# Pooled and local attention with a mish MLP: a new order of VectorE's and ScalarE's work in the steady blocks

## The diff under test

In the steady blocks all three helpers of TensorE now go by half slots. VectorE does, for each half slot, inverses, combine, maxima, split of x and pooled k, and at the end of each pair the split of g; before, the split of g came ahead of the split of x, the maxima and pooled k. ScalarE does a unit's exps at the burst's half slot plus 1, two half slots sooner than before, and rounds x before the mish that follows where it had stood behind. The inverses and GpSimd's normalizing go to the burst's half slot plus 2. TensorE's own order is left alone.

```diff
--- before.py
+++ after.py
@@ -56,7 +56,6 @@
 GB = 3
 EARLY_OUT = 3
 SOONER = 3
-TO_EXPS = 3
 TO_TURNS = 6
 
 EXP_TABLES = "natural_log_exp_and_others"
@@ -92,7 +91,8 @@
 
 SCORES_AT = {half_slot(n): n for n in range(2 * HP + 1, UNITS)}
 OUTPUTS_AT = {half_slot(n + 1): n for n in range(2 * HP, UNITS)}
-EXPS_AT = {(half_slot(n) + TO_EXPS) // 2: n for n in range(2 * HP, UNITS)}
+EXPS_AT = {max(half_slot(n) + 1, 2 * FT): n for n in range(2 * HP, UNITS)}
+INVERSES_AT = {max(half_slot(n) + 2, 2 * FT): n for n in range(2 * HP, UNITS)}
 TURNS_AT = {half_slot(n) + TO_TURNS: n for n in range(2 * HP, UNITS)}
 
 
@@ -538,15 +538,14 @@
                 pool_q(8)
                 normalize_band(7)
                 normalize_pooled(7)
-                for g in range(FT, FT * BLOCKS):
-                    if g in EXPS_AT:
-                        normalize_band(EXPS_AT[g])
-                        normalize_pooled(EXPS_AT[g])
-                    for h in (2 * g, 2 * g + 1):
-                        if h in TURNS_AT and TURNS_AT[h] + 1 < UNITS:
-                            pool_q(TURNS_AT[h] + 1)
-                        if h in OUTPUTS_AT and OUTPUTS_AT[h] < PAIRS:
-                            pool_v(OUTPUTS_AT[h])
+                for h in range(2 * FT, 2 * FT * BLOCKS):
+                    if h in INVERSES_AT:
+                        normalize_band(INVERSES_AT[h])
+                        normalize_pooled(INVERSES_AT[h])
+                    if h in TURNS_AT and TURNS_AT[h] + 1 < UNITS:
+                        pool_q(TURNS_AT[h] + 1)
+                    if h in OUTPUTS_AT and OUTPUTS_AT[h] < PAIRS:
+                        pool_v(OUTPUTS_AT[h])
 
             @block.tensor
             def _(pe):
@@ -1044,22 +1043,21 @@
                 split_x(7)
                 band_maxima(8)
                 pooled_maxima(8)
-                for g in range(FT, FT * BLOCKS):
-                    if g in EXPS_AT:
-                        band_inverses(EXPS_AT[g])
-                        pooled_inverses(EXPS_AT[g])
-                    for h in (2 * g, 2 * g + 1):
-                        if h in OUTPUTS_AT:
-                            combine(OUTPUTS_AT[h])
-                    split_g(g)
-                    for h in (2 * g, 2 * g + 1):
-                        if h in OUTPUTS_AT:
-                            split_x(OUTPUTS_AT[h])
-                        if h in SCORES_AT:
-                            band_maxima(SCORES_AT[h])
-                            pooled_maxima(SCORES_AT[h])
-                        if h in TURNS_AT and TURNS_AT[h] < PAIRS:
-                            pool_k(TURNS_AT[h])
+                for h in range(2 * FT, 2 * FT * BLOCKS):
+                    if h in INVERSES_AT:
+                        band_inverses(INVERSES_AT[h])
+                        pooled_inverses(INVERSES_AT[h])
+                    if h in OUTPUTS_AT:
+                        combine(OUTPUTS_AT[h])
+                    if h in SCORES_AT:
+                        band_maxima(SCORES_AT[h])
+                        pooled_maxima(SCORES_AT[h])
+                    if h in OUTPUTS_AT:
+                        split_x(OUTPUTS_AT[h])
+                    if h in TURNS_AT and TURNS_AT[h] < PAIRS:
+                        pool_k(TURNS_AT[h])
+                    if h % 2 == 1:
+                        split_g(h // 2)
 
             @block.scalar
             def _(act):
@@ -1257,28 +1255,22 @@
                 mish(15)
                 upsample(7)
                 round_x(7)
-                for g in range(FT, FT * BLOCKS):
-                    if g in EXPS_AT:
+                for h in range(2 * FT, 2 * FT * BLOCKS):
+                    if h in EXPS_AT:
                         act.preload_act_table_set(EXP_TABLES)
-                        band_exp(EXPS_AT[g])
-                        pooled_exp(EXPS_AT[g])
+                        band_exp(EXPS_AT[h])
+                        pooled_exp(EXPS_AT[h])
                         act.preload_act_table_set(MISH_TABLES)
-                    if 2 * g in TURNS_AT:
-                        copy_band(TURNS_AT[2 * g])
-                        copy_pooled(TURNS_AT[2 * g])
-                    if 2 * g in OUTPUTS_AT:
-                        upsample(OUTPUTS_AT[2 * g])
-                    mish(g)
-                    if 2 * g in OUTPUTS_AT:
-                        round_x(OUTPUTS_AT[2 * g])
-                    if 2 * g + 1 in TURNS_AT:
-                        copy_band(TURNS_AT[2 * g + 1])
-                        copy_pooled(TURNS_AT[2 * g + 1])
-                    if 2 * g + 1 in OUTPUTS_AT:
-                        upsample(OUTPUTS_AT[2 * g + 1])
-                        round_x(OUTPUTS_AT[2 * g + 1])
-                    if g % FT == 1:
-                        copy_out(g // FT - 1)
+                    if h in TURNS_AT:
+                        copy_band(TURNS_AT[h])
+                        copy_pooled(TURNS_AT[h])
+                    if h in OUTPUTS_AT:
+                        upsample(OUTPUTS_AT[h])
+                        round_x(OUTPUTS_AT[h])
+                    if h % 2 == 0:
+                        mish(h // 2)
+                    if h % (2 * FT) == 3:
+                        copy_out(h // (2 * FT) - 1)
                 copy_out(BLOCKS - 1)
```

## The program it belongs to

```python
def sm_attn(qq, kk, vv):                       # softmax attention of one head
    s = scale * np.matmul(qq, kk.transpose(0, 1, 3, 2))
    a = np.exp(s - np.max(s, axis=-1, keepdims=True))
    return np.matmul(a / (np.sum(a, axis=-1, keepdims=True) + 1e-09), vv)
# q, k, v: 4 x 8 heads x 576 x 64, f32; factor = 4
q_d, k_d, v_d = (means of q, k, v over groups of 4 positions)
out_up = np.repeat(sm_attn(q_d, k_d, v_d), factor, axis=2)
mask = np.abs(pos[:, None] - pos[None, :]) < factor
out_local = (the same softmax attention of q, k, v, with scores outside mask at -1e9)
x = (out_up + out_local) as 2304 tokens x 512
h = x @ w_in                                   # 512 x 2048
g = h * np.tanh(log1p(exp(h)))                 # mish
return g @ w_out                               # 2048 x 512
```

## The kernel as it stood

| | |
|---|---|
| time, median of 3 runs | 492.64 us (492.59 to 493.41) |
| span of the profiled execution | 491.7 us |
| TensorE matmul busy | 478.7 us (97%) |
| VectorE busy | 237.5 us (48%) |
| ScalarE busy | 201.6 us (41%) |
| GpSimd busy | 112.5 us (23%) |
| chain that ended last, TensorE's share | 91% |
| one activation table load (32 of them) | 1.283 us |

### One profiled run, no edit

How to read it: one execution, slowest core, us unless ns; L and a number is a source line. 1 busy time by engine, 2 the same in 40 slices (tenths; PEclk the granted TensorE clock), 3 DMA queues, 4 the chain that set the end, 5 groups by cost and what they waited for, 6 DMA issues and landing times.

```text
span 491.7 us, 10850 instructions
## 1 busy us (share of the span) xinstructions
PE 478.7 (97%) x4380; PEld 429.9 (87%) x4380; DVE 237.5 (48%) x495; ACT 201.6 (41%) x434; POOL 112.5 (23%) x188
## 2 busy tenths in 40 slices
PE   8688999999999999999999999999999999999997
PEld 7578898989989988999889889898998898999995
DVE  4847888454653644544635345435355253222220
ACT  3668476654633424525514444244355151211111
POOL 4788714323203303023022022022020110000000
PEclk9979999999999999999999999999999999999999
DMA  7994075133330230530300301101112000100001
GB/s 260 296 367 138 1 257 170 49 88 95 112 110 18 91 109 1 173 105 6 109 24 33 122 1 55 58 1 57 67 55 57 23 0 2 65 0 1 0 1 64
DMA packets 23729, 39.89 MB, mean 81 GB/s; under 512 B 2688, under 2 KB 12160, under 8 KB 23680
## 3 DMA queue, kind: packets, MB, share of 16 engines
q1 hardware_dynamic: 23680, 39.21, 25.1%
HBM read 34.48 MB, written 4.72 MB: 80 GB/s over the span
## 4 chain that ended last, share of the span: by engine, by line
PE 91%; DMA 3%; SPq 2%; DVE 1%; issue 1%; ACT 1%; POOL 1%; DVEq 0%; POOLq 0%
PE banks L731 40%; PE banks L716 39%; PE banks L666 2%; PE banks L647 2%; PE banks L586 2%; DMA v_win<-in_v_win 2%; PE banks L685 2%; PE banks L619 1%; PE banks L629 1%; PE banks L601 1%; SPq L334 1%; DMA w_out_raw<-in_w_out 1%; ACT w_in_high L1130 1%; POOL prob_pool L482 0%; POOL prob L474 0%
## 5 line engine op out<-in xcount | busy, mean ns | idle before, releaser
L716 PE MATMUL banks<-x_high,w_in_high 128*128 128x384 f32 x384 | 130.7, 340 | 1.8 <-DVE g_low L948 1.5
L946 DVE CAST g_high<-banks 128x384 fp32r<-128x384 f32 x96 | 53.3, 555 | 162.7 <-PE banks L731 121.3
L716 PE MATMUL banks<-x_high,w_in_low 128*128 128x384 f32 x384 | 129.4, 337 | 0.0
L716 PE MATMUL banks<-x_low,w_in_high 128*128 128x384 f32 x384 | 128.8, 335 | 0.0
L1139 ACT ACTIVATE banks<-banks 128x384 f32<-128x384 f32 x96 | 45.4, 476 | 194.2 <-PE banks L716 194.0
L731 PE MATMUL banks<-w_out_high,g_high 128*128 128x512 f32 x288 | 115.1, 400 | 0.0
L731 PE MATMUL banks<-w_out_high,g_low 128*128 128x512 f32 x288 | 113.4, 394 | 0.0
L731 PE MATMUL banks<-w_out_low,g_high 128*128 128x512 f32 x288 | 113.1, 393 | 0.0
L474 POOL TENSOR_TENSOR prob<-prob,small 128x432 f32<-128x432 f32 x24 | 22.7, 944 | 253.7 <-DVE small L907 253.7
L716 PEld LDWEIGHTS banks<-x_high,w_in_high 128*128 128x128 f32 x384 | 72.1, 188 | 5.9 <-DVE g_low L948 2.2
L716 PEld LDWEIGHTS banks<-x_low,w_in_high 128*128 128x128 f32 x384 | 72.1, 188 | 2.8
(11 more groups left out here) (72 smaller groups left out, 489.3 us busy)
## 6 DMA issues: line engine op xcount, KB each, us to landing
v_win<-in_v_win SPq DMA_DIRECT2D x24, 256.0 KB, 3.3
v_in<-in_v SPq DMA_DIRECT2D x32, 168.0 KB, 4.3
k_t<-in_k SPq DMA_DIRECT2D x16, 290.0 KB, 3.7
q_t<-in_q SPq DMA_DIRECT2D x24, 192.0 KB, 3.9
out<-stage SPq DMA_DIRECT2D x17, 256.0 KB, 2.1
k_win<-in_k_win SPq DMA_DIRECT2D x20, 216.0 KB, 4.0
w_out_raw<-in_w_out SPq DMA_DIRECT2D x16, 256.0 KB, 5.0
w_in_raw<-in_w_in SPq DMA_DIRECT2D x16, 256.0 KB, 10.0
```

Source lines behind the costliest of these rows:

```text
L716: last = nc.tensor.matmul(hidden[:, g % HB, 0:TB], w, x[:, k, cols], start=(k == 0 and i == 0), stop=(k == KT - 1 and i == 2))
L946: nc.vector.tensor_copy(g_high[:, g % GB], x).then_inc(g_rounded, 1)
```

## A guess before measuring

The prediction took TensorE to bound the steady blocks, with nothing to be won and no helper's result late, so its terms summed to 0. It forecast 492.7 us, between 492.0 and 494.0, with 0.80 for within 0.2%.

## Timing with the edit

The kernel now needs 2.8% more time.

The changed kernel takes 506.19 us (505.57 to 507.07, 4 runs) against 492.62 us (492.13 to 493.41, 4 runs): a ratio of 1.0275, 95% interval 1.0246 to 1.0305. It is 13.6 us slower; 492.7 us had been forecast. The profiled execution took 507.07 us, its span is 505.3 us.

The account below looks back on a forecast made before the run.

Parts of the forecast that it names:

- TensorE is full and its work is unchanged, so nothing can be won: Steady blocks: TensorE is busy 60.00 of 60.00 us from 200 to 260, matmuls unchanged; faster by over 0.2% given 0.06.
- 0.4 us of slack is left at a burst: Slot with a burst: split of g ends near 222.8, first product two slots on loads weights at 223.20; 0.4 us left.
- Before, there were 2.5 us of slack: Same slot, kernel before: split of g ran ahead of x's rounding and the maxima, from 219.51; 2.5 us slack.
- The exps are not late: After a burst: exps hold ScalarE until about 224.1, that slot's split of g ends near 225.8, TensorE needs it near 227.6.
- The strongest way to slower: 0.4 us at 12 bursts inside blocks, 497.4 us: VectorE's chain runs 0.8 us longer than summed, TensorE waits 0.4 us at each of about 12 bursts inside blocks; slower 0.14.

## Review

### Why the prediction was wrong: the burst that was read was not the tightest one

Main cause: at the first burst of each of four blocks no second product follows the burst at once, so that the first product which needs the split of g comes one second product, 2.1 us, sooner after the burst than elsewhere. VectorE's new order makes the split end 5.73 us after ScalarE's upsample begins, and with nothing else in the way TensorE's step there grows by 1.64 us, four times (measured with a third output stage, the buffer to which ScalarE copies the output for its store). A wait of ScalarE for the output's store adds 0.3 to 1.8 us each, and in the profiled execution one idle stretch was followed by TensorE at a granted clock of 0.50, in a slot that took 1.57 us longer. Together this is 11.1 us of the 13.6.

- **"TensorE is full and its work is unchanged, so nothing can be won"**: borne out. No variant without these stalls was clear of the kernel before: 492.76, 492.62 and 492.13 us against 492.1 to 492.3 of before beside them.
- **"0.4 us of slack is left at a burst"**: this is the step that failed. The slack was read at one burst inside a block and taken for every burst. There it was nearly right: the split ended 0.27 us ahead of the weight load that needs it. With the split of g back ahead of the maxima and the exps, inverses and normalizing back at their old times at a block's first burst alone, the kernel took 492.76 us, ratio 1.0003: the new order is free at all the others. At a block's first burst the slack is negative: 5.7 us of chain from upsample on, against some 4.1 us until the need (5.73 less the 1.64 of the longer step; at the burst inside a block there were 6.0). The code says so beforehand: `if f >= LAG: second_product(j, f - LAG)` does nothing for f = 2, where the first burst is.
- **"Before, there were 2.5 us of slack"**: true of the burst that was read, not of a block's first one. In the kernel before, the split of g ended 0.24 us ahead of the weight load at the first burst of block 2, and 0.05, 0.05 and 1.47 us ahead of it in blocks 1, 3 and 4, with the split already at the head of VectorE's queue behind combine.
- **"The exps are not late"**: wrong at the same bursts. With the split of g put back and the exps left early the kernel still took 502.06 us, since mish of the next slot stood behind the exps and both table loads. With a third output stage as well, and so free of the wait for the store, this costs 0.7 us a block (494.99 us, ratio 1.0053). In the changed kernel itself it is hidden: TensorE already stands for the earlier split, and VectorE's order alone gave 505.01 us. The two causes overlap and don't add.
- **The wait for the store was not in the sum.** ScalarE's third copy of a block's output stands for the store of the first one (1.66 to 1.81 us in three of the four blocks, 3.27 in the other), just ahead of the block's first burst. The kernel before has that wait too (1.65 to 3.42 us). It loses nothing by it that shows, but has little slack left (with the split of g put back and three output stages there is no such wait, and the slack at all four first bursts is 1.7 us); with the slack gone the wait reaches TensorE. With a third output stage the longer steps fell from 1.9 to 3.4 us to 1.64 us each, and the time to 499.27 us.
- **Where a second product was put back behind the burst, the loss went.** With the second products 2 slots behind instead of 3, and three output stages, all the changed orders together took 492.62 us, ratio 1.0006.
- **"The strongest way to slower: 0.4 us at 12 bursts inside blocks, 497.4 us"**: the mechanism, VectorE's chain outlasting the work that TensorE has left, was the right one; the place and the size were wrong. Those 12 bursts gave nothing, the four others 1.9 to 3.4 us each.
- **Rounding x ahead of the mish that follows changes nothing.** Bursts stand at odd half slots only, and there x was already rounded ahead of the next mish.

Open: some 2 us of the timed difference. In the profiled pair they lie ahead of block 1, where the programs are the same, and that start scatters by over 5 us between traces; whether the changed kernel starts late as a rule, or its untraced runs had longer stalls, these runs don't settle.

### What to carry to other kernels

A dependency for which a trace shows no wait can still have no slack: here it was 0.05 to 0.24 us in three blocks out of four. When an engine off the critical path is reordered, list every place in which the period is irregular (first slots of a block, where a pipeline lag leaves the filling work out, or extra copies and stores fall in) and sum the chain against the TensorE work that hides it there; one burst from the middle of the block says nothing of them. When two moves are made at once, undo each alone: here each alone costs, they overlap, and either one undone still leaves most of the loss.

### What the runs showed of the hardware

After some of its stalls TensorE soon ran at half speed. The busy time by stretch of the changed kernel around the stall of block 3, the clock in the column behind POOL:

```profile
core 0: us, PE busy (x) PEld busy (x) DVE busy (x) ACT busy (x) POOL busy (x), PEclk, DMA share, GB/s
288.00:291.00 3.00, 0.00 (x0) 0.00 (x0) 2.93 (x7) 1.61 (x6) 0.00 (x0) 1.00 0.31 97
291.00:292.00 1.00, 0.88 (x5) 0.89 (x6) 0.93 (x5) 0.98 (x3) 0.10 (x1) 0.98 0.00 0
292.00:295.40 3.40, 3.40 (x12) 3.21 (x11) 1.16 (x3) 1.52 (x3) 2.46 (x5) 0.50 0.02 5
295.40:300.00 4.60, 4.60 (x29) 4.22 (x28) 1.11 (x2) 0.75 (x2) 0.00 (x0) 1.00 0.00 0
```

TensorE stood for 3.2 us, restarted at full speed, and had a granted clock of 0.50 (1.2 instead of 2.4 GHz) from 292.0 to 295.4, with work to do: 12 matmuls in 3.4 us, and a slot 1.57 us longer. The three shorter stalls of this kernel (1.73 to 1.88 us) were not followed by it. With the split of g put back everywhere and the exps left early, a stall of 2.36 us in block 2 was followed by it and one of 2.33 us in block 1 was not, so the length of the stall alone does not decide. The Trainium skill ("TensorE: Matmul & The Clock Gate", "HAM oscillation — how this bites in real kernels") tells of waits for DMA data after which the next matmuls start at the low rate. The rows agree that a wait can cost the clock; they differ in that the matmuls here started at full rate, and the drop came some 0.9 us after the restart.
